# Slot parts under the attention's rings moved in front of the gap between two layers of an attention and MoE kernel

### What does this kernel compute?

```python
# q, k, v: 4 batches x 8 heads x 576 x 64; window 128
x = attention(q, k, v)                  # 2304 x 512
logits = x @ phi                        # 2304 x 32
d = softmax over tokens(logits)
slot_input = (d.T @ x).reshape(8, 4, 512)
for e in range(8):                      # the two layers of the slot MoE
    h = np.maximum(slot_input[e] @ w1[e], 0.0)      # w1[e]: 512 x 1024
    slot_out[e] = h @ w2[e]                         # w2[e]: 1024 x 512
c = softmax over slots(logits)
x = c @ slot_out.reshape(32, 512)
...
for e in range(8):                      # second MoE
    out += P[:, e:e + 1] * (np.maximum(x @ w1[e], 0.0) @ w2[e])
```

### What was edited?

The order in which the buffers serve the first 22 parts is another. Before: late 0, 1; mid 2 to 5; late 6; first 7; ring 8 to 14; w1 15, 16; early 17 to 20; late 21. After: late 0, 1; mid 2 to 5; late 6; first 7; ring 8 to 10; early 11 to 14; late 15; ring 16 to 19; w1 20, 21. The reused buffers are those of parts 2 to 6 and 11 to 15 (before 2 to 6 and 17 to 21). The third early part is sent two steps before the last product of the attention with v, for which v's ring slots are renumbered, and the fourth behind the last. The second MoE's first weights wait for part 21 to be used (before: part 16), and ScalarE's first weight copies, which go over the ring buffers, wait for the parts that now lie there.

```diff
@@ -87,13 +87,15 @@
     BUFFERS = LATE_RAW + MID_RAW + 1 + RAW_RING + W1_RAW + EARLY_RAW
     MID_FROM = 2
     OPENING_FROM = MID_FROM + MID_RAW + 1
-    RING_FROM = OPENING_FROM + 1
-    W1_FROM = RING_FROM + RAW_RING
-    EARLY_FROM = W1_FROM + W1_RAW
-    LATE_BUFFERS = (0, 1, OPENING_FROM - 1, BUFFERS - 1)
-    PREFETCH_ORDER = [OPENING_FROM] + list(range(RING_FROM, W1_FROM)) + list(range(MID_FROM, MID_FROM + MID_RAW)) + list(range(W1_FROM, EARLY_FROM))
-    REUSED = list(range(MID_FROM, OPENING_FROM)) + list(range(EARLY_FROM, BUFFERS))
-    assert len(REUSED) == PARTS - BUFFERS and REUSED[-1] == BUFFERS - 1
+    FIRST_RING = 3
+    EARLY_FROM = OPENING_FROM + 1 + FIRST_RING
+    LAST_LATE = EARLY_FROM + EARLY_RAW
+    RING_AT = list(range(OPENING_FROM + 1, EARLY_FROM)) + list(range(LAST_LATE + 1, LAST_LATE + 1 + RAW_RING - FIRST_RING))
+    W1_FROM = RING_AT[-1] + 1
+    LATE_BUFFERS = (0, 1, OPENING_FROM - 1, LAST_LATE)
+    PREFETCH_ORDER = [OPENING_FROM] + RING_AT + list(range(MID_FROM, MID_FROM + MID_RAW)) + list(range(W1_FROM, BUFFERS))
+    REUSED = list(range(MID_FROM, OPENING_FROM)) + list(range(EARLY_FROM, LAST_LATE + 1))
+    assert len(REUSED) == PARTS - BUFFERS and W1_FROM + W1_RAW == BUFFERS
     LOGITS_FROM = 1
     COMB_FROM = 8
     COMB_EARLY = 3
@@ -236,7 +238,8 @@
 
         late_raw = place(X_AT, ROWS_END, *[(f"late_raw{i}", [P, PART]) for i in range(LATE_RAW)])
         early_raw = place(0, SOFT_AT, *[(f"early_raw{i}", [P, PART]) for i in range(EARLY_RAW)])
-        slot_raw = late_raw[0:2] + mid_raw + late_raw[2:3] + [first_raw] + ring_raw + w1_raw + early_raw + late_raw[3:4]
+        slot_raw = late_raw[0:2] + mid_raw + late_raw[2:3] + [first_raw] + ring_raw[0:FIRST_RING] + early_raw
+        slot_raw = slot_raw + late_raw[3:4] + ring_raw[FIRST_RING:] + w1_raw
         assert len(slot_raw) == BUFFERS and all(slot_raw[i] is late_raw[j] for j, i in enumerate(LATE_BUFFERS))
 
 
@@ -379,6 +382,12 @@
                 return t_other[:, DOUBLE.index(i), lo, :, :]
             return t_split[:, i, lo, :, :]
 
+        def v_slot(u):
+
+            return (u + 1) % V_RING
+
+        assert v_slot(TILES - 4) == 0 and v_slot(TILES - 3) == 1
+
         def first_half(s):
 
             return bank[3 + 2 * s].rearrange("p (f t c) -> p f t c", f=2, t=2)
@@ -449,6 +458,8 @@
                 if n == EARLY_FROM + 1:
                     sp.wait_ge(scores_read, GROUP_HEADS * QUADS)
                 if n == EARLY_FROM + 2:
+                    sp.wait_ge(pv_ready, QUADS - 2)
+                if n == EARLY_FROM + 3:
                     sp.wait_ge(pv_ready, QUADS)
                 if n >= BUFFERS:
                     sp.wait_ge(part_used, buffer_of(n) + 1)
@@ -470,12 +481,12 @@
                     sp.wait_ge(scores_ready, HEADS * (t - K_RING + 2))
                 sp.dma_start(k_ring[:, 2 * (t % K_RING):2 * (t % K_RING) + 2, :, :], k[t]).then_inc(k_loaded[t % K_RING], 16)
                 if t == 0:
-                    sp.dma_start(v_ring[HALF:P, 0, :], v[0:HALF, :]).then_inc(v_loaded[0], 16)
+                    sp.dma_start(v_ring[HALF:P, v_slot(0), :], v[0:HALF, :]).then_inc(v_loaded[0], 16)
                 if t + 1 >= V_RING:
 
                     sp.wait_ge(pv_ready, 2 * (t + 1 - V_RING + 2))
                 rows = min(P, N - (t * P + HALF))
-                sp.dma_start(v_ring[0:rows, (t + 1) % V_RING, :], v[t * P + HALF:t * P + HALF + rows, :]).then_inc(v_loaded[(t + 1) % V_RING], 16)
+                sp.dma_start(v_ring[0:rows, v_slot(t + 1), :], v[t * P + HALF:t * P + HALF + rows, :]).then_inc(v_loaded[(t + 1) % V_RING], 16)
                 if t == 1:
                     sp.dma_start(phi_sb[:, :, :], phi.rearrange("(t p) s -> p t s", p=P)).then_inc(small_loaded, 16)
                     sp.dma_start(gate_sb[:, :, :], w_gate.rearrange("(t p) s -> p t s", p=P)).then_inc(small_loaded, 16)
@@ -484,13 +495,13 @@
 
             for n in LATE_BUFFERS[0:GROUP_LATE]:
                 load_part(n)
-            for n in range(EARLY_FROM, BUFFERS):
+            for n in range(EARLY_FROM, LAST_LATE + 1):
                 load_part(n)
             sp.wait_ge(part_used, 2)
             sp.dma_start(w2_first[:, :, :], rows_first(moe_w2[0])).then_inc(w2_loaded, 16)
             for n in range(BUFFERS, PARTS):
                 load_part(n)
-            sp.wait_ge(part_used, EARLY_FROM)
+            sp.wait_ge(part_used, BUFFERS)
             for j in range(DT):
                 sp.dma_start(w1_rows[:, j, :], moe_w1[0][j * P:(j + 1) * P, :]).then_inc(w1_first_loaded[j], 16)
 
@@ -520,7 +531,7 @@
             pool.wait_ge(window_ready, 3)
             pool.affine_select(out=outside, in_=outside, compare_op=ALU.is_ge, fill=MASKED / SCALE,
                                base=-1, pattern=[[1, 2 * P]], channel_multiplier=-1).then_inc(window_ready, 1)
-            pool.memset(v_ring[0:HALF, 0, :], 0.0).then_inc(v_cleared, 1)
+            pool.memset(v_ring[0:HALF, v_slot(0), :], 0.0).then_inc(v_cleared, 1)
             pool.memset(ones[:, :], 1.0).then_inc(consts_ready, 1)
             pool.memset(ident[:, :], 0.0).then_inc(consts_ready, 1)
             pool.wait_ge(consts_ready, 2)
@@ -643,7 +654,7 @@
 
             def values(u, rows, hp, j):
                 h = 2 * hp + j
-                return v_ring[rows, u % V_RING, h * HD:(h + 1) * HD]
+                return v_ring[rows, v_slot(u), h * HD:(h + 1) * HD]
 
             def pv_to(side, hp, j):
                 return bank[(6, 2)[side]][j * HD:(j + 1) * HD, hp * HALF:(hp + 1) * HALF]
@@ -1124,14 +1135,15 @@
                 comb_hi(g)
             act.wait_ge(w2_loaded, 16)
             for i in (B11, B21):
-                act.wait_ge(part_used, RING_FROM + i + 2)
+                act.wait_ge(part_used, RING_AT[i + 1] + 1)
                 weight_hi(0, 0, i, w2_first, first=True)
             act.wait_ge(part_used, PARTS // 2)
             act.activation(hid_rows[:, :], bank[2][:, :], ACT.Copy).then_inc(rows_copied, 1)
             for g in range(COMB_EARLY, COMB_EARLY + 2):
                 comb_hi(g)
-            assert MADE_ORDER[0:2] == (B11, B21) and (B11, B21) == (0, 1) and RING_FROM + RAW_RING <= PARTS // 2
+            assert MADE_ORDER[0:2] == (B11, B21) and t_split.shape[1] == RAW_RING
             for i in MADE_ORDER[2:]:
+                act.wait_ge(part_used, RING_AT[min(i + 1, RAW_RING - 1)] + 1)
                 weight_hi(0, 0, i, w2_first, first=True)
             act.wait_ge(part_used, PARTS)
             act.wait_ge(col_inv_ready, 1)
```

### What does the profiler show before the change?

The page is one execution under the profiler, slowest core; times in us unless marked ns, Lnnn a source line. Parts: engine busy times, 40 slices in busy tenths (PEclk is TensorE's granted clock), DMA queues, the critical chain, the costliest instruction groups (busy, mean ns, idle before and its releaser), DMA issues.

```text
span 978.5 us, 25639 instructions
## 1 busy us (share of the span) xinstructions
PE 953.3 (97%) x9740; PEld 892.9 (91%) x9740; DVE 728.2 (74%) x2023; ACT 562.7 (58%) x1370; POOL 616.0 (63%) x563
## 2 busy tenths in 40 slices
PE   6999999899999999999999999999999999999998
PEld 5777765599999999999999999999999999999998
DVE  6777856388887788768876886688668867886775
ACT  5767624254666675557654765476546654665542
POOL 4554420064978497849784978497849784978443
PEclk9999999899999999999999999999999999999999
DMA  5778879702002200220022002200220022001111
GB/s 204 250 280 280 285 277 351 303 2 87 1 2 87 87 1 2 88 87 1 1 88 87 1 2 87 87 1 1 87 87 2 1 87 88 1 1 44 44 45 65
DMA packets 36952, 87.70 MB, mean 90 GB/s; under 512 B 3040, under 2 KB 3040, under 8 KB 36832
## 3 DMA queue, kind: packets, MB, share of 16 engines
q1 hardware_dynamic: 36832, 86.07, 24.5%
HBM read 81.35 MB, written 4.72 MB: 88 GB/s over the span
## 4 chain that ended last, share of the span: by engine, by line
PE 84%; DVE 7%; ACT 3%; DMA 3%; issue 2%; SPq 0%; DVEq 0%; ACTq 0%
PE bank L963 22%; PE bank L965 21%; PE bank L967 21%; PE bank L923 7%; PE bank L851 2%; PE bank L641 2%; PE bank L906 2%; ACT scores L1028 1%; PE bank L630 1%; PE bank L689 1%; DMA late_raw<-slot_w_in 1%; DVE acc L1560 1%; DMA q_ring<-q_tiles 1%; PE bank L674 1%; DVE s_sum L1488 1%
## 5 line engine op out<-in xcount | busy, mean ns | idle before, releaser
L558 POOL TENSOR_TENSOR s_split<-s_sum,s_split 128x512 fp32r<-128x512 f32 x288 | 367.4, 1296 | 190.7 <-ACT s_split L1112 187.8
L1560 DVE SCALAR_TENSOR_TENSOR acc<-bank,gate_now,acc 128x256 f32<-128x256 f32 x441 | 223.9, 519 | 147.5 <-PE bank L967 146.7
L1112 ACT ACTIVATE s_split<-s_sum 128x512 fp32r<-128x512 f32 x288 | 181.5, 632 | 253.9 <-DVE s_sum L1471 138.6
L963 PE MATMUL bank<-t_split,s_split 128*128 128x256 f32 x1008 | 281.0, 279 | 3.1 <-DVE acc L1560 2.9
L965 PE MATMUL bank<-t_split,s_split 128*128 128x256 f32 x1008 | 279.1, 277 | 0.0
L967 PE MATMUL bank<-t_split,s_split 128*128 128x256 f32 x1008 | 279.0, 277 | 0.0
L963 PEld LDWEIGHTS bank<-t_split,s_split 128*128 128x128 f32 x1008 | 189.3, 188 | 7.9 <-DVE acc L1560 4.1
L967 PEld LDWEIGHTS bank<-t_split,s_split 128*128 128x128 f32 x1008 | 189.8, 188 | 0.0
L965 PEld LDWEIGHTS bank<-t_split,s_split 128*128 128x128 f32 x1008 | 189.3, 188 | 0.0
L963 PE MATMUL bank<-t_split,a 128*128 128x256 f32 x576 | 161.0, 280 | 0.3 <-DVE acc L1554 0.3
L965 PE MATMUL bank<-t_split,a 128*128 128x256 f32 x576 | 159.7, 277 | 0.0
(11 more groups left out here) (224 smaller groups left out, 1979.8 us busy)
## 6 DMA issues: line engine op xcount, KB each, us to landing
raw<-big_w_in SPq DMA_DIRECT2D x14, 2048.0 KB, 8.0
mid_raw<-slot_w_in SPq DMA_DIRECT2D x8, 1024.0 KB, 8.7
early_raw<-slot_w_in SPq DMA_DIRECT2D x8, 1024.0 KB, 7.4
ring_raw<-slot_w_in SPq DMA_DIRECT2D x7, 1024.0 KB, 6.9
late_raw<-slot_w_in SPq DMA_DIRECT2D x6, 1024.0 KB, 8.6
q_ring<-q_tiles SPq DMA_DIRECT2D x18, 256.0 KB, 5.9
k_ring<-k_tiles SPq DMA_DIRECT2D x18, 256.0 KB, 6.6
out_rows<-acc SPq DMA_DIRECT2D x18, 256.0 KB, 2.0
```

The source lines that it names most:

```text
L558: pool.tensor_tensor(s_split[:, i, 1, :, :], s_sum[:, i, :, :], s_split[:, i, 0, :, :].bitcast(F32), ALU.subtract)\
L963: pe.matmul(to, left[:, 0, f, :], t_place(parity, k, 0)[:, f, :], start=(f == 0 and k in FRESH), stop=False, skip_group_check=k not in FRESH)
L1112: act.activation(s_split[:, i, 0, :, :], s_sum[:, i, :, :], ACT.Copy).then_inc(s_hi_ready, 1)
L1560: done = dve.scalar_tensor_tensor(out=to, in0=got, scalar=gate, in1=to, op0=ALU.mult, op1=ALU.add)
```

### How fast was the old version?

| | before |
|---|---|
| median of three runs | 981.24 us |
| the profiled execution, its time | 980.32 us |
| its span | 978.5 us |
| TensorE busy | 953.3 us (97%) |
| VectorE, ScalarE, GpSimd busy | 728.2, 562.7, 616.0 us |
| bytes moved, mean rate | 87.70 MB, 90 GB/s |
| mean granted clock of TensorE | 0.997 |
| products of the slot MoE (L851), first and last start | 140.5 and 180.6 us |

### Faster or slower?

Change in run time: -0.44%.

The changed kernel takes 976.28 us (median of 8 runs, 975.26 to 977.9) against 980.73 us before (8 runs, 978.28 to 984.09). The ratio is 0.9956, with a 95% interval of 0.9938 to 0.9974: 4.3 us faster, 2.5 to 6.1.

The account below looks back on a forecast made before the run. The prediction took transfers of slot parts as the bound: 3.0 us from the closed pause and about 2 us from the clock gave 4.5 us, weighed to 4.2, so 981.2 - 4.2 = 977.0 us, range 975.2 to 979.2.

Parts of the forecast that it names:

- Where the change acts: Around the change, up to the second MoE's first product: the kernel is bound by the transfers of slot parts.
- The pause in the transfers: Transfers at 163 to 166 us: refills queued earlier close the hole, worth 3.0 us; the last part and weights come 2.9 us earlier.
- The clock: TensorE from 177 us: shorter idle probably keeps the granted clock at 1.00, saving about 2 us up to the weights' arrival.
- The third early part sent sooner: Idle stretch after 129 us: sent some 7 us sooner, but the stream behind waits for TensorE at 142.5 us; given nothing.
- The sum: Second MoE's first product ends 4.5 us earlier, 3 if the clock falls; weighed to 4.2 us, passed on by the experts.
- The way to a slower kernel: Moved parts, needed from 154 us instead of 162, land late; a further 14 us would cost 3, giving 984 us; slower 0.04.

### Why was the prediction right in its direction and total, and off in one term?

**The main cause.** The gain comes from the last five transfers of slot parts being sent before the stream of transfers runs dry. They wait for buffers that now become free before the gap between the layers; they leave from 154.4 us on where they left at 163.95. Their transfers then run on without the pause that lay at 163 to 166 us. With everything else of the change kept and only these five held back to their old times, the kernel took 982.01 us, 1.0009 of the kernel before (0.9994 to 1.0024): all of the gain was lost. With the new order of the buffers alone, and the third early part (the third of the four that lie under the attention's rings) sent as late as before, it took 976.14 us, as much as the changed kernel (976.28).

**Where the change acts.** The prediction took the transfers up to the second MoE's first product to be the bound. That held: the last part's products wait 1.49 us for their transfer after the change too, and with one 1 MB transfer left out the kernel was a further 1.9 us faster (1.6 us in the stage).

**The pause in the transfers, 3.0 us.** This is the term that was mis-sized. The forecast was that the pause at 163 to 166 us, worth 3.0 us of transfers at full rate, would close and the last part of the weights be there 2.9 us sooner. The pause closed as forecast, but the last part started 2.07 us sooner, counted from the first part's products (37.17 against 39.24 us), not 2.9. That it started at 176.83 us where 176.8 was forecast is luck: 0.87 us of it were an attention that happened to be done sooner in that profile. That figure was the shortfall of the mean rate, summed over the pause. A transfer has landed only when the slowest of its shares has, and the mean rate doesn't show that one. The profile after shows the difference at the end of the stream. The mean rate breaks off at 179.5 us, but the last weights landed at 181.8 (issued at 169.8, 12.0 us to landing), behind a tail at a falling share of the 16 engines. Before, it broke off at 184 us, with the last weights landed at 184.8. Counted from the first part, the bulk was over 3.6 us sooner (39.8 against 43.5), the landing only 2.1 us (42.1 against 44.3). The tail of the kernel after, in windows of 0.5 us (the last two numbers are the DMA share and GB/s), and the end of the stream in the kernel before, in windows of 1 us:

```profile
179.00:179.50 0.50, 0.50 (x6) 0.50 (x6) 0.00 (x0) 0.00 (x0) 0.00 (x0) 1.00 1.00 410
179.50:180.00 0.50, 0.50 (x5) 0.39 (x4) 0.18 (x1) 0.00 (x0) 0.00 (x0) 1.00 0.47 188
180.00:180.50 0.50, 0.50 (x7) 0.16 (x9) 0.50 (x2) 0.00 (x0) 0.00 (x0) 1.00 0.25 98
180.50:181.00 0.50, 0.50 (x16) 0.33 (x12) 0.07 (x1) 0.00 (x0) 0.00 (x0) 1.00 0.18 74
```

```profile
183.00:184.00 1.00, 1.00 (x9) 0.92 (x7) 0.00 (x0) 0.00 (x0) 0.00 (x0) 0.78 0.99 406
184.00:185.00 1.00, 1.00 (x13) 0.54 (x16) 0.73 (x2) 0.00 (x0) 0.00 (x0) 1.00 0.11 41
```

The Trainium skill, "DMA: Bandwidth & Descriptors", section "Why a DMA increments its semaphore by 16 and not by 1", says that a transfer's engines finish independently and that only the full count of 16 means that all data has landed; by that rule the slowest engine sets the landing, and the tail of this trace (a DMA share of 0.47, then 0.25, then 0.18, with the last weights still out) agrees.

The times at which the sixteen increments of each transfer arrived, read from the traces, show what the pause had done. In the kernel before, the sixteen came within 1.84 us for the part that landed last ahead of the pause (at 164.87 us), and within 0.42 us for the first one behind it (at 169.04); for the last part they came within 0.54 us. In the changed kernel, which has no pause, they came within 1.98 to 2.09 us from 161 us to the end. So the old pause cost time at full rate, and gave a part of it back: the engines came out of it together, and the last part did not wait 1.5 us for the slowest of them. That is more than the 0.8 us by which the forecast was off. The pause does not always do this. With the early sending alone in the old kernel (2.33 us ahead of the pause, 0.65 for the last part) and with the refills held back in the new one (1.93 and 0.55) it did. In the old kernel with its waits filled it did not (2.31 and 1.94), and there the last part started 40.92 us after the first, 1.7 us later than in the kernel before. That was not the filling's doing: its sixteen increments were still 2.07 us apart at 170.23 us, and the first filler ran at 174.23. What decides it was not sought, and each kernel has one profile. The end of that kernel's stream has the same tail:

```profile
184.00:184.50 0.50, 0.50 (x6) 0.14 (x9) 0.50 (x2) 0.00 (x0) 0.00 (x0) 1.00 0.64 262
184.50:185.00 0.50, 0.50 (x13) 0.33 (x16) 0.25 (x1) 0.00 (x0) 0.00 (x0) 1.00 0.11 41
185.00:185.50 0.50, 0.50 (x16) 0.28 (x11) 0.00 (x0) 0.00 (x0) 0.00 (x0) 1.00 0.18 57
```

**The clock, about 2 us more up to the arrival of the weights.** The forecast was that TensorE's shorter waits would leave the granted clock at 1.00. They did in the profile: TensorE's waits for transfers ahead of the last part were 0.94 and 1.49 us, where they had been 1.27, 1.54 and 0.62, the clock stayed at 1.00, and from the start of the last part's products to the gate's product (the second MoE's gate, right behind that MoE's first product) it took 5.60 us in place of 6.81. That is 1.2 us, where the prediction's own sum had 4.5 - 3.0 = 1.5 us. Filling the waits of the old kernel with matmuls whose results are not used gave 5.57 us at a clock of 1.00, so the clock is what the 1.2 us are. It is not safe: with the new order alone the last wait was 1.50 us against 1.49, and the clock fell to 0.50, with 6.50 us. Its worth for the whole kernel stays open, since the filled kernel was 1.5 us faster with an interval from 3.0 faster to 0.2 slower. The Trainium skill, "TensorE: Matmul & The Clock Gate", section "HAM oscillation — how this bites in real kernels", describes matmuls that wait for transfers and then start at the lower clock; the trace of the kernel before agrees, with 1.00 up to 176 us, 0.81 from 176 to 177 and 0.50 from there, in the second of its three waits for a part.

**The third early part sent sooner, worth nothing.** The forecast gave nothing to the part that the change sends some 7 us sooner, as the transfers behind it wait for TensorE. This held. Done alone in the old kernel it left the stretch from the first part's products to the gate's product at 46.04 us against 46.05: the bytes went out before 134 us, and the queue then stood empty until TensorE's second part let it send the next 2 MB.

**The sum.** The two terms measured make 2.07 + 1.21 = 3.28 us, against 4.5 forecast and 4.2 after weighing; the timed gain is 4.3 us (2.5 to 6.1), which holds both. So the total, 977.0 us forecast and 976.28 measured, is nearer than the term of the pause deserves, and that is luck. The remaining 1 us is not explained by the stage. In the pair of profiles it lies in the attention, where the change only renumbers v's ring slots; a part of it was there early, as TensorE's 101st matmul started at 17.18 us before and at 16.84 after. The end of the attention lay anywhere from 138.08 to 140.53 us in the profiles of seven kernels. That the renumbering is worth something there was not tried apart from the early sending; the two together were 1.2 us faster in the old kernel, with an interval from 2.8 faster to 0.6 slower.

The clock recorded for each run names a second candidate. The profiled run of the kernel before has a mean granted clock of 0.997, and its 29 runs have 0.993 to 0.998 with a median of 0.995, so most of them spent more time at the lower level than the profile shows. Their times go with it: 978.3 to 979.1 us in the three runs at 0.998, 980.6 to 984.5 in the twelve at 0.995. The changed kernel has 1.000 in six of its eight runs and 0.998 in two. A longer wait lowers the clock and takes time itself, so this doesn't say which of the two costs what. Filling the waits raised the old kernel's clock to 0.998 to 1.000 and gained the 1.5 us above.

**The way to a slower kernel.** The parts moved to the front were feared late. They were not: no wait for a transfer stands before the products of parts 11 to 15 (153.26 to 157.5 us), and the last of the five landed at 141.6 us. The prediction reckoned that this part would have to come 14 us later than it does to cost 3 us. From its own rows, 137.31 + 8.3 + 14 makes 159.6 us, only 2 us behind the 157.56 at which TensorE reached that place before; it would have taken some 15.

### What carries over to other kernels?

When a stream of transfers bounds a stage, look for the moment at which its queue runs empty, and ask which buffer's release it waits for. Buffers that are reused should serve the earliest pieces that they can, so that their release comes before the queue is dry; sending a piece sooner at a place where the next transfer waits for something else only moves the pause. Size such a pause by the landings on both sides of it, not by the shortfall of the mean rate, as a pause can also let the DMA engines come together again, and don't credit a higher granted clock as certain when waits of the same kind remain.

### What did the runs show of the hardware?

After about 36 us of transfers without a pause (143.5 to 179.5 us) the 16 DMA engines ended about 2 us apart: the mean rate broke off at 179.5 us, the last of the data landed at 181.8, and the sixteen increments of that last transfer came within 1.98 us. In the kernel before, whose stream had paused at 163 to 166 us, the rate broke off at 184 us, the last data landed at 184.8, and the sixteen came within 0.52 us. Of four kernels whose stream paused there, three came out of it with the sixteen within 0.42 to 0.58 us for the next transfer, and one with 2.07.

The same wait of 1.5 us for the last part ended once at a granted clock of 1.00 and once at one on its way to 0.50, in two kernels that differ only 40 us earlier.

The runs of the kernels with the pause at 163 to 166 us were spread further than those without: 6.5 us between the fastest and slowest of 29 runs of the kernel before, 6.8, 6.5 and 4.7 us in 12 runs each of the early sending alone, the filled waits and the held-back refills; but 2.6, 2.4 and 1.9 us in the 8, 6 and 6 runs of the changed kernel, the new order alone and the left-out refill. The fastest runs of before and after are 3.0 us apart (978.28 and 975.26), near the 3.28 us of the stage. In the kernels with the pause whose waits are not filled, a part of the spread goes with the granted clock (0.991 to 0.998 there, 0.998 to 1.000 without the pause). In the one with its waits filled the clock was 0.998 to 1.000 and the spread as wide. A pause that lets the engines come together in some runs and not in others, worth 1.7 us between two profiles, would do that, but with one profile for each kernel it is not shown.
